# Two chained gated layers on one core: a load moved, layer one's side work placed in other units, two products swapped, and the last unit and last sum cut in halves

## The diff under test

It has six parts. The load of `lower_bound` goes from GpSimd's queue to the front of SyncE's. In layer one ScalarE rounds the two doubled forms of the next stage's input (`double_high`) at the end of units 3 and 4 of a stage in place of 4 and 5, and VectorE makes their low parts in units 4 and 5 in place of 5 and 6; the scan is written in halves at the same places in VectorE's order. GpSimd's preparation of layer two's weights has its units listed. In the first unit of stage 2, products 1 and 2 are swapped. The last unit's sums, activation and roundings go by halves of 480 tokens. And the very last output block is summed in two parts of 240 tokens, the second in another PSUM bank, and transposed, copied and stored in two parts.

```diff
-W2_FIRST, W2_STEP = 3, 3
+W2_UNITS = (3, 8, 11, 16, 19, 24, 27, 32)
...
+            sp.dma_start(rows[:, :], lower_bound.rearrange("(k p) -> k p", p=P)).then_inc(s_rows, 16)
             load_first(sp, f_logit, stage_f, 0, slice(0, 2), s_f0[0])
             load_first(sp, f_logit, stage_f, 1, slice(0, GROUPS), s_f0[1])
...
-            pool.dma_start(rows[:, :], lower_bound.rearrange("(k p) -> k p", p=P)).then_inc(s_rows, 16)
...
-                pool.wait_ge(s_product, len(PRODUCTS) * (W2_FIRST + W2_STEP * pair + step))
+                pool.wait_ge(s_product, len(PRODUCTS) * (W2_UNITS[pair] + step))
...
@@ scalar, layer one, at the end of a unit
-                if j in (4, 5):
-                    (double_high if ahead < STAGES1 else double2_high)(ahead, j - 4)
+                if ahead < STAGES1 and j in (3, 4):
+                    double_high(ahead, j - 3)
+                if ahead == STAGES1 and j in (4, 5):
+                    double2_high(ahead, j - 4)
...
@@ scalar, the last unit
+            keep_product(END, BANK_A, KEEP_M1, 1)
+            bend(END - 1)
+            keep_product(END, BANK_D, KEEP_M5, 3)
+            g_high(END - 1, 0)
+            g_high(END - 1, 1)
+            keep_product(END, BANK_A, KEEP_U2, 4)
+            end_ramp(0)
+            end_square(0)
+            act.wait_ge(s_sum, 2 * (END - PLAIN) + end_part(1, 0))
+            keep_product(END, BANK_A, KEEP_U3, 7)
+            end_bend(0)
+            end_high(0, 0)
+            end_ramp(1)
+            end_high(1, 0)
+            end_square(1)
+            end_bend(1)
+            end_high(0, 1)
+            end_high(1, 1)
...
+            act.wait_ge(s_rows_last, 2)
+            nc.scalar.activation(last_rows[0:ROWS, 1, 0:2 * P], U[0:ROWS, BANK_C, 0:2 * P], ACT.Copy
+                                 ).then_inc(s_rows_copied, 1)
+            act.wait_ge(s_rows_copied, 2)
+            store_rows(act, 1, slice(0, 2))
...
@@ vector, the end
+            def copy_last():
+                dve.wait_ge(s_finished, KH + 1)
+                nc.vector.tensor_copy(last_cols[:, 0, 0:last_w], S[:, 1, 0:last_w]).then_inc(s_copied, 1)
+                dve.wait_ge(s_finished, KH + 2)
+                nc.vector.tensor_copy(last_cols[:, 1, 0:PART], S[:, 3, 0:PART]).then_inc(s_copied, 1)
+                nc.vector.tensor_copy(last_cols[:, 1, PART:last_w], S[:, 3, PART:last_w]).then_inc(s_copied, 1)
+                dve.wait_ge(s_finished, KH + 3)
+                dve.wait_ge(s_copied, 3)
+                nc.vector.tensor_tensor(last_cols[:, 1, PART:last_w], U[:, BANK_D, 0:PART],
+                                        last_cols[:, 1, PART:last_w], ALU.add).then_inc(s_copied, 1)
...
@@ vector, layer one, at the start of a unit (sum_early stays where it was)
-                if inputs and j == 3:
-                    scan(ahead, 0)
+                if inputs and j in (3, 6):
+                    scan_half(ahead, j // 3 - 1, 1)
+                    scan_carry(ahead, j // 3 - 1)
                 if inputs and j == 4:
                     sum_early(ahead)
-                if inputs and j == 6:
-                    scan(ahead, 1)
...
-                if inputs and j == 5:
-                    double_low(ahead, 0)
-                if inputs and j == 6:
-                    double_low(ahead, 1)
+                if inputs and j in (4, 5):
+                    double_low(ahead, j - 4)
...
                 if inputs and j in (2, 5):
                     drive(ahead, j // 4)
+                    scan_half(ahead, j // 4, 0)
...
@@ tensor, the end
+                for u, e in chunks:              # ((END - 1, 1), (END, 0), (END, 1))
+                    add_part(u, e, 0, range(KH))
+                add_part(END - 1, 1, 1, range(KH))
+                add_part(END, 0, 1, (0,))
+                add_part(END, 1, 1, (0,))
...
+                for e in (0, 1):
+                    for k in range(3):
+                        mm = part(S[:, 3, 0:PART], slice(last_w, last_w + PART), e, k, False, e == 1 and k == 2)
+                mm.then_inc(s_finished, 1)
+                pe.wait_ge(s_sum, 2 * (END - PLAIN) + len(END_PARTS))
+                for e in (0, 1):
+                    for k in range(3):
+                        mm = part(U[:, BANK_D, 0:PART], slice(last_w + PART, 2 * last_w), e, k, e == 0 and k == 0,
+                                  e == 1 and k == 2)
+                mm.then_inc(s_finished, 1)
...
+                pe.wait_ge(s_copied, 1)
+                turn_rows(BANK_A, 0, range(4))
+                pe.wait_ge(s_copied, 2)
+                turn_rows(BANK_C, 1, (0, 1))
+                pe.wait_ge(s_copied, 4)
+                turn_rows(BANK_B, 1, (2, 3))
...
@@ tensor, unit PLAIN
+                    pe.wait_ge(s_leaky, chunk(u - 1, 0))
+                    product(u, 2)
                     pe.wait_ge(s_leaky, chunk(u - 1, 1))
-                product(u, 1)
-                product(u, 2)
+                    product(u, 1)
```

More of the change, by code:

```diff
@@ L134, in build @@
         ROWS = last_w // 4
+        PART = last_w // 2
+        END = UNITS - 1
+        END_PARTS = ((0, 0), (1, 0), (0, 1), (1, 1))
         last_cols = keep[:, 0:KH]
@@ L205, in build @@
         s_out_last = sem("s_out_last")
+        s_finished = sem("s_finished")
         s_copied = sem("s_copied")
@@ L208, in build @@
         s_rows_copied = sem("s_rows_copied")
+        s_rows_end = sem("s_rows_end")
         def w_plain(j, part):
@@ L244, in g_of, with part_of, end_part @@
             return G[:, slot, part, 0:n]
+        def part_of(ap, h):
+            return ap[:, h * last_w:(h + 1) * last_w]
+        def end_part(e, h):
+            return END_PARTS.index((e, h)) + 1
         def by_halves(ap):
@@ L287, in store_last, with store_rows @@
                 ).then_inc(s_out_last, 16)
-        def store_rows(eng, d):
+        def store_rows(eng, d, groups):
             at = STARTS[STAGES - 1] + last_w
-            eng.wait_ge(s_rows_copied, d + 1)
-            eng.dma_start(out[at:at + last_w, d * P:(d + 1) * P].rearrange("(g p) c -> p g c", p=ROWS),
-                          last_rows[0:ROWS, d].rearrange("p (g c) -> p g c", c=P)).then_inc(s_out_last, 16)
+            eng.dma_start(out[at + groups.start * ROWS:at + groups.stop * ROWS, d * P:(d + 1) * P]
+                          .rearrange("(g p) c -> p g c", p=ROWS),
+                          last_rows[0:ROWS, d, groups.start * P:groups.stop * P].rearrange("p (g c) -> p g c", c=P)
+                          ).then_inc(s_out_last, 16)
         block = ctx.enter_context(nc.Block())
@@ L421, in _ @@
             store_last(sp, 1, (0, 1))
-            for d in range(KH):
-                store_rows(sp, d)
+            sp.wait_ge(s_rows_copied, 1)
+            store_rows(sp, 0, slice(0, 4))
+            sp.wait_ge(s_rows_end, 1)
+            store_rows(sp, 1, slice(2, 4))
             sp.wait_ge(s_out, 16 * STORES * (STAGES - 1 - STAGES1))
-            sp.wait_ge(s_out_last, 16 * (2 * 4 + 2))
+            sp.wait_ge(s_out_last, 16 * (2 * 4 + 3))
         @block.gpsimd
@@ L745, in _ @@
                     single_high(ahead, 4)
-            for u in range(SECOND, UNITS + 2):
+            for u in range(SECOND, END):
                 s, j = u // PAIRS, u % PAIRS
-                live = u < UNITS
                 ahead = s + 1
-                if live:
-                    keep_product(u, BANK_A, KEEP_M1, 1)
+                keep_product(u, BANK_A, KEEP_M1, 1)
                 if u == SECOND:
                     leaky(u - 1, 1)
-                elif u - 1 < UNITS:
+                else:
@@ L756, in _ @@
                     bend(u - 1)
-                if live:
-                    keep_product(u, BANK_D, KEEP_M5, 3)
-                if SECOND < u <= UNITS:
+                keep_product(u, BANK_D, KEEP_M5, 3)
+                if SECOND < u:
                     g_high(u - 1, 0)
-                after_end = live and j == 0 and u > SECOND
-                if u <= UNITS and not after_end:
+                after_end = j == 0 and u > SECOND
+                if not after_end:
                     g_high(u - 1, 1)
-                if live:
-                    keep_product(u, BANK_A, KEEP_U2, 4)
+                keep_product(u, BANK_A, KEEP_U2, 4)
@@ L766, in _ @@
                 if after_end:
                     g_high(u - 1, 1)
-                if u > SECOND and j == 1 and live:
+                if u > SECOND and j == 1:
                     for i in (0, 1, 2):
                         take(s - 1, i)
-                if live and j in (4, 5) and ahead < STAGES:
+                if j in (4, 5) and ahead < STAGES:
                     double2_high(ahead, j - 4)
-                if live and j == 7 and ahead < STAGES:
+                if j == 7:
                     for i in (0, 1, 2):
@@ L775, in _ @@
                         single_high(ahead, i)
-                if live:
-                    keep_product(u, BANK_A, KEEP_U3, 7)
```

(137 more changed lines are left out.)

## The computation

```python
sig = 1.0 / (1.0 + np.exp(-f_logit))
f = lower_bound + (1.0 - lower_bound) * sig
h[t] = f[t] * h[t - 1] + (1 - f[t]) * x[t]         # attn_out
a = attn_out @ w1_in;  a = maximum(0.01 * a, a)    # layer one
y = a @ w1_out
b = y @ w2_in                                      # layer two
b = where(b >= 1, b, where(b <= -1, 0, (b + 1)**2 / 4))
out = b @ w2_out
```

## The kernel as it stood

| | |
|---|---|
| median of 3 runs | 996.93 us (996.49 to 997.83) |
| the profiled execution, own time | 997.88 us |
| the profiled execution, span | 996.0 us |
| PE busy | 987.8 us (99%) |
| DVE busy | 750.8 us (75%) |
| ACT busy | 734.0 us (74%) |
| POOL busy | 171.5 us (17%) |
| chain that ended last, PE's share | 98% |
| mean granted TensorE clock | 0.999 |

### One profiled run, no edit

The page is one execution under the profiler, slowest core; times in us unless marked ns, Lnnn a source line. Parts: engine busy times, 40 slices in busy tenths (PEclk is TensorE's granted clock), DMA queues, the critical chain, the costliest instruction groups (busy, mean ns, idle before and its releaser), DMA issues.

```text
span 996.0 us, 11869 instructions
## 1 busy us (share of the span) xinstructions
PE 987.8 (99%) x4390; PEld 822.4 (83%) x4390; DVE 750.8 (75%) x778; ACT 734.0 (74%) x1015; POOL 171.5 (17%) x180
## 2 busy tenths in 40 slices
PE   8999999999999999999999999999999999999998
PEld 7988888888888888888888888888888888888886
DVE  5877678578677766845668798888888878878786
ACT  6876867767767767676777787787787778678764
POOL 3413144233233310001101101201110110110000
PEclk9999999999999999999999999999999999999999
DMA  8533333324344140053430011110200201100112
GB/s 201 124 70 74 85 95 97 113 67 117 121 112 101 71 115 1 1 206 130 166 120 14 1 43 22 21 43 4 40 11 34 43 0 40 31 13 1 22 22 40
DMA packets 158568, 65.45 MB, mean 66 GB/s; under 512 B 138860, under 2 KB 148014, under 8 KB 158510
## 3 DMA queue, kind: packets, MB, share of 16 engines
q1 hardware_dynamic: 152734, 48.27, 20.2%
q0 software_dynamic: 3616, 15.73, 4.1%
q10 hardware_dynamic: 2160, 0.70, 0.3%
HBM read 40.70 MB, written 23.99 MB: 65 GB/s over the span
## 4 chain that ended last, share of the span: by engine, by line
PE 98%; DVE 1%; DMA 0%; ACT 0%; issue 0%; POOL 0%; POOLq 0%; DVEq 0%
PE S L1189 51%; PE U L1176 42%; PE U L1141 4%; DMA extra<-in_lower_bound_dram 0%; PE S L1229 0%; PE U L1107 0%; DVE H L932 0%; PE S L1099 0%; DVE G L937 0%; DVE V L804 0%; ACT extra L619 0%; ACT extra L624 0%; DVE keep L1092 0%; ACT extra L547 0%; DVE keep L959 0%
## 5 line engine op out<-in xcount | busy, mean ns | idle before, releaser
L1189 PE MATMUL S<-G,W_down 128*128 128x512 f32 (+2 forms) x2280 | 560.2, 387 | 0.0
L1189 PEld LDWEIGHTS S<-G,W_down 128*128 128x128 f32 x2280 | 427.9, 188 | 85.4
L1176 PE MATMUL U<-VF,W_up 128*128 128x512 f32 (+1 forms) x1848 | 459.9, 388 | 0.1
L1176 PEld LDWEIGHTS U<-VF,W_up 128*128 128x128 f32 x1848 | 346.4, 188 | 71.6 <-DVE H L919 0.9
L602 ACT ACTIVATE keep<-U 128x512 f32<-128x512 f32 (+1 forms) x352 | 208.9, 594 | 215.6 <-PE U L1176 215.5
L937 DVE TENSOR_TENSOR G<-H,G 128x1024 fp32r<-128x1024 f32 (+3 forms) x208 | 238.4, 1147 | 97.1 <-ACT G L651 96.6
L651 ACT ACTIVATE G<-H 128x1024 fp32r<-128x1024 f32 (+3 forms) x208 | 200.4, 986 | 4.5 <-DVE H L932 2.0
L932 DVE SCALAR_TENSOR_TENSOR H<-H,extra 128x1024 f32<-128x1024 f32 (+1 forms) x96 | 116.4, 1213 | 45.2 <-ACT extra L629 40.1
L919 DVE TENSOR_TENSOR H<-U,keep 128x1024 f32<-128x1024 f32 (+1 forms) x88 | 107.2, 1219 | 49.5 <-ACT keep L602 48.8
L911 DVE TENSOR_TENSOR H<-U,keep 128x1024 f32<-128x1024 f32 (+1 forms) x88 | 106.8, 1213 | 36.3 <-PE U L1176 35.9
L613 ACT ACTIVATE H<-H 128x1024 f32<-128x1024 f32 x80 | 84.4, 1055 | 0.0
(11 more groups left out here) (91 smaller groups left out, 398.4 us busy)
## 6 DMA issues: line engine op xcount, KB each, us to landing
ready_up<-G POOLq DMA_DIRECT2D x8, 896.0 KB, 3.9
W_up<-ready_up SPq DMA_DIRECT2D x8, 896.0 KB, 6.4
extra<-in_f_logit_dram SPq DMA_DIRECT2D x44, 128.0 KB, 3.2
extra<-in_x_dram SPq DMA_DIRECT2D x44, 128.0 KB, 3.2
middle<-sent SPq DMA_DIRECT2D x22, 256.0 KB, 3.4
V<-middle SPq DMA_DIRECT2D x5, 1024.0 KB, 4.9
out_dram<-extra SPq DMA_DIRECT2D x40, 128.0 KB, 2.7
ready_down<-G POOLq DMA_DIRECT2D x8, 512.0 KB, 2.9
```

The source lines that it names most:

```text
L1176: mm = nc.tensor.matmul(U[:, bank, 0:w], w_form(j, wp, a), v_form(stage, vp, b), start=fresh and i == 0, stop=i == 2, skip_group_check=True)
L1189: return nc.tensor.matmul(S[:, 2 * d + h, 0:w], W_down[:, j, wp, at], g_of(u, e, gp)[:, h * w:(h + 1) * w], start=j == 0 and e == 0 and k ...
```

## Timing with the edit

Run time stayed within half a per cent, up by 0.32%.

The changed kernel took 1000.17 us in the median of 6 runs (999.67 to 1001.12), the kernel before 996.90 us in its 6 runs (996.49 to 997.90). The ratio is 1.0032, with a 95% interval of 1.0019 to 1.0045: slower by 3.2 us, between 1.9 and 4.5.

What follows compares the result with a forecast made beforehand. The prediction took TensorE to bound the kernel, with no idle time between first products and last. Its sum was 996.9 - 0.9 (head) - 0.7 (end) + 3.8 (layer one), about 999.1 us; it predicted 999.0, between 996.4 and 1000.9.

Steps and rivals of the forecast that it cites:

- the middle: Layer one: ScalarE's late copy stalls TensorE's fourth product in four stages that prepare a next input, 3.8 us added.
- The head: Kernel start: TensorE's 1.51 us wait for the lower bound goes, first gate load starts 0.4 us later; 0.9 us gained.
- the end: Last unit: 0.45 us stall goes, last copy half as wide, against twelve narrow matmuls and queued transposes; 0.7 us gained.
- The size of a step: Layer one, each of four stages: TensorE's stall waiting for ScalarE's copy of the first product, about 0.95 us.
- GpSimd's new units: GpSimd's preparation of layer two's weights at its new pace: claimed to change nothing on the path.
- the swap of the two products: Products 1 and 2 in the first unit of stage 2: claimed to change nothing on the path.

Runs made afterwards that it cites:

- the end alone: The kernel before with only the last unit by halves and the last sum in two parts of 240 tokens: 997.63 us against 997.61 us, ratio 0.9996.

## Review

### Why the prediction was right, and what it mis-sized

**The main cause.** The kernel became 3.2 us slower because one rounding on ScalarE, that of the first doubled form of the next stage's input, was moved to a place where the sum that its wait asks for isn't made yet. (It doesn't read that sum; the wait was written once for both forms.) VectorE makes the sum (the early sum) only behind a subtraction and two transposes, and has it 3.1 us after ScalarE is free; ScalarE works in order, so its copy of a product behind the rounding is late, and TensorE waits for that copy once in each of four stages. Unit by unit, the changed kernel falls behind the kernel before in four steps of 1.16 to 1.29 us in exactly those units, 4.95 us together with the few hundredths right behind them, and nowhere else in the middle by more than 0.06 us. The head and the end give back about 1.7 us of it. With the rounding put back the steps are gone, and the kernel is 2.3 us faster than before. With the rounding moved alone the kernel took 5.5 us more; its trace has the four steps, and another stall of 1.5 us that is told below. With the rounding left in its new place and only the wait of the first form taken off, it again was 2.3 us faster than before.

**The direction and the mechanism** were forecast (999.0 us, between 996.4 and 1000.9): that TensorE has no idle time between the first products and the last, that the middle can therefore only lose, and the chain from the early sum over the rounding and the copy to TensorE's fourth product of the unit. The trace of the changed kernel shows it almost to the tenth: in stage 3 the copy ends at 215.68 us, and the fourth product starts at 215.73, where by the matmuls ahead of it (213.40 us and six at 0.227) it was due at 214.76, 0.97 us late against 0.95 forecast.

**The size of a step** was too small: 0.95 us forecast, 1.24 measured (4.95 over four). The stall did not end with the first copy. ScalarE still had an activation between this copy and the next, so the next was late as well; the weight loads wait twice in each of the four places, and the nine matmuls after the stall take 2.23 us to the next group, where they took 2.04 before (215.98 to 218.02 us). In that stage the two parts, 0.97 and 0.19 us, are the whole step of 1.16. Over the four stages the forecast 3.8 us were 4.95, 1.15 too few. What the medians leave for the head and the end together is a gain of 1.68 us, where 1.6 was forecast, so nearly all of the miss is this term.

**The end** was forecast to give 0.7 us and gave 0.65 in the traces, a size that the timed runs of the end alone can't tell from nothing. The forecast counted a stall of 0.45 us; that was the idle time of the weight loads, and the matmuls themselves lost about 0.35 us there (24 of them took 5.71 us, and 24 of the same width without a stall 5.36). The forecast set twelve narrow matmuls in place of six wide ones against the gain; that cost next to nothing: the first six of 240 columns took 0.66 us, 0.11 each, half of what 480 columns cost (0.217).

**The head** was forecast to give 0.9 us: a wait of 1.51 us for the lower bound goes, and the first gate load starts later. The lower bound loaded first, alone, gave 0.2 us by the medians and 0.9 us by the ratio, with an interval from 2.1 faster to 0.3 slower. With the rounding put back, only the head and the end show in the trace, and that kernel was 2.3 us faster, between 1.3 and 3.2; less 0.65 us for the end, that leaves about 1.6 us for the head. The medians of the change leave about 1.0 us (the measured 3.27 is 4.95 less 0.65 less 1.03), and the two traces alone would have said 2.5. The first ten up-projection matmuls start at 12.31, 11.80 and 12.41 us in the three traces with the load on GpSimd's queue, and at 10.04, 10.35, 9.95 and 12.34 us in the four with it on SyncE's. An early start does not always last: the one at 9.95 us was 2.36 us ahead of the kernel before, but only 0.58 us at the first unit of stage 2, with waits of 0.44 us for VectorE and 0.44 us for ScalarE in between. That the head gains is likely, its size is not settled. The price that the forecast set against it shows in the issue and not in the landing: SyncE issued the first gate load at 1.14 us in place of 0.74, yet in three of four traces the block was used at 3.50 or 3.51 us, where it was used at 3.85 to 3.97 in the three with the load on GpSimd's queue.

**GpSimd's new units** were called neutral. In the changed kernel by itself no step shows a price; but they do have an effect. With the rounding moved and GpSimd's old units kept, a fifth step of 1.52 us appears, where GpSimd's subtraction of 2.13 us and VectorE's meet and the latter takes 2.56 us for its usual 0.68. With the new units a cast of 0.61 us and a shorter subtraction of GpSimd stand there, VectorE's takes 1.02 us, and TensorE doesn't wait. So beside the moved rounding the new units seem to save that stall; the traces show it, but no run changed the units alone. The Trainium skill says in "SBUF — State Buffer", section "Who interferes with whom", that a VectorE instruction with two SBUF inputs contends with a GpSimd instruction that reads SBUF. The trace agrees: both subtractions read two SBUF tiles, and VectorE's, begun 0.11 us after GpSimd's, ends 0.54 us after GpSimd's end. In the kernel before, the same GpSimd work falls beside a VectorE addition with one input in PSUM, and that one keeps its 1.23 us. No effect of the swap of the two products shows: the changed kernel's lead is 2.51 us at the start of that unit's products and 2.47 us a unit later, and against the kernel before the other traces lose 0.30 and 0.35 us there with the swap and 0.13 to 0.29 us without it.

### What to carry to other kernels

When work is moved earlier on an in-order engine, look up when what it waits for is made, not only where the engine has room: the 0.6 us rounding fitted ScalarE's idle 0.76 us, but the sum in its wait came 3 us later, and whatever stands behind it in program order inherits the wait. A wait that covers several operations should be split to what each one reads; here the first form did not need the sum, and that one condition was worth the 4.95 us of the traces. Where single executions scatter by over a microsecond at the head, set the traces side by side unit by unit; steps of 0.1 us in the middle can then be told, which the medians can't.

### What the runs showed of the hardware

Matmuls of 240 columns cost 0.11 us each (six from 991.35 to 992.01 us in the trace of the changed kernel, at a granted clock of 1.00), and those of 480 columns 0.217, so halving the columns halved the time, although the mean weight load in the profile's page is 188 ns; the six weight loads of that group took 0.85 us together.

The time at which the first loads land varies between executions with the same order of loads: the gate's first block was used at 3.51, 3.50 and 3.50 us in three traces with the lower bound first, and at 4.45 us in the fourth, whose kernel differs only in later places.

A VectorE subtraction of 128x512 with both inputs in SBUF took 2.56 us when it started 0.11 us after a GpSimd subtraction of 2.13 us, and 1.02 us when it started 0.14 us after a GpSimd cast of 0.61 us; the median of the ten subtractions of that line is 0.683 and 0.682 us in the two traces.
